# Reordering the queues of a transform stage: raw loads, gates, mirrors and the first tile table

## The chip, the core and the metric

The kernel runs on one core of a Trainium2 chip. The metric is the device time of one execution in microseconds, compared as the median of several runs.

## The reference

```python
X = np.fft.fft(np.fft.fft(x, axis=1), axis=2).real        # x: 8 x 3072 x 256
x = X.reshape(8 * 3072, 256)
xn = x / (norm(x) + 1e-6); en = emb / (norm(emb) + 1e-6)   # 8 experts
logits = xn @ en.T / tau; e = argmax(logits); gate = softmax(logits)[e]
y = gate * (relu(x @ w1[e]) @ w2[e])                       # w1 256x1024, w2 1024x256
logits2 = y @ w_gate; e2 = argmax(logits2); gate2 = softmax(logits2)[e2]
out = gate2 * (relu(y @ v1[e2]) @ v2[e2])
```

## The kernel before

The program has a transform stage (eight batches of 3072 rows) and an experts stage (two layers of 103 tiles of 256 tokens). All engines have their own queue, written by hand, and meet by semaphores; nothing is scheduled for them.

**A batch of the transform.** VectorE adds and subtracts the input `xin` for each half `h` of the features (`butterflies`, L599) into planes of `arena`. TensorE multiplies these with `fm` in six pairs of classes through three banks `vbank` (`first_transform`, L849), ScalarE copies the banks to `vt` (L980). Then TensorE multiplies `vt` with `rowm` in twelve row tiles through `rbank` (`second_transform`, L884), and ScalarE copies them to `ab` (L1011). From `ab` VectorE makes half of each output row and its router logits (`combine`, L674, four quarters; `route`, L685, four parts), and ScalarE the other half, which is its mirror image (`mirror`, L997), the squares for the norm (`square`, L992), their roots (L1035), the exponentials of the gates (`gate_exps`, L963) and the token number of each record. POOL then scatters 24 slots of finished records `yrec` to DRAM by expert (L577). `yrec` is a ring of five quarters of six slots.

**Weights beside it.** In each batch one expert's first-layer weights are split into a high and a low half: SP loads eight raw pieces (L403), ScalarE makes `high` (L954), VectorE `low` (L597), SP stores both (L417, L421). Pieces 4 to 7 are the second matrix; TensorE also turns them between the halves (`turn_weights`, L824, L833) and multiplies them with the second router (`gate_weights`, L837, L845), whose result is split too: `wg_high` (L990), `wg_low` (`gate_low`, L669, L672; called the gate split here), stored by `gate_columns` (L426, L431).

**Order around the change.** `raw`, `high` and `low` have four buffers; piece n + 4 is loaded after piece n is stored. SP stores one piece, loads the x of the next batch, then goes on; `gate_columns` comes at a batch's end. ScalarE makes `high` of pieces 4 to 7 behind pairs 0 to 3 of the first half, and those of the next batch behind pairs 2 to 5 of the second. Mirrors and squares of a quarter lie between row tiles from tile 6 on; the last two quarters, the root and the tokens end the batch. VectorE does the `combine` and `route` of batch b inside the second half's butterflies of b + 1, at numbered places (`between`). POOL waits for the whole batch's mirrors.

**Into the experts.** VectorE makes a table of the first 15 tiles (`table_begin`, `table_end`) from `fill`, the rows of each expert so far (seven batches); SP waits for it and for the scatters of those batches, then loads the first tile. TensorE turns it after row tile 9 of batch 7 (L1433) and goes on to the first up projection (L1451).

## Time and profile before

| | us |
|---|---|
| median of 3 runs (2770.04 to 2770.32) | 2770.29 |
| profiled execution | 2776.64 |
| its span | 2774.9 |
| PE busy (96% of the span) | 2661.3 |
| DVE busy (46%) | 1283.0 |
| ACT busy (42%) | 1161.7 |
| POOL busy (23%) | 636.2 |

PE is TensorE's matmuls, DVE VectorE, ACT ScalarE, POOL GpSimd, SPq the queue from which SyncE starts transfers. Busy time is a mean over the span: the transform fills the first 450 us, the experts the rest. A wait is put down to the engine or transfer whose semaphore came last.

### The profile page before, as it was taken

The page shows a single profiled execution, that of the slowest core. Times are in us where ns is not written, and L with a number is a line of the kernel's source. Part 1 is how long each engine was busy: PE and PEld are TensorE (multiplying, and loading weights), DVE is VectorE, ACT ScalarE, POOL GpSimd, SP SyncE. Part 2 cuts the span into 40 slices and gives each one's busy share as a digit, 9 for nine tenths or more (in the row PEclk, how much of TensorE's full clock was granted, in tenths as well). Part 3 has the DMA queues.
Part 4 walks back from the last instruction along what each step waited for, and adds up shares of the span by engine and source line. Part 5 has one row for each costly group of instructions (what it writes and reads, how often), then busy time and mean ns, then how long its engine had stood idle before and what let it go on. Part 6 is the DMA issues. An engine that isn't in the chain of part 4 may idle for free. (4 is left out here: it accounts for less than half of the span.)

```text
span 2774.9 us, 62957 instructions
## 1 busy us (share of the span) xinstructions
PE 2661.3 (96%) x22942; PEld 2416.6 (87%) x22942; DVE 1283.0 (46%) x3886; ACT 1161.7 (42%) x2463; POOL 636.2 (23%) x645
## 2 busy tenths in 40 slices
PE   6788887999999999999999999999999999999998
PEld 5777777999999999999999899999999999999997
DVE  8888883544444444444444443233233333332332
ACT  3654654444444434344344333333333334333332
POOL 2456554311111111111111111111111111111111
PEclk9998999999999999999999999999999999999999
DMA  9678865567545363535534142662522514163320
GB/s 294 175 205 237 231 177 187 155 219 259 192 164 183 94 250 97 181 113 171 189 109 162 52 140 78 220 246 83 204 69 75 204 47 140 47 246 112 100 86 29
DMA packets 253656, 431.58 MB, mean 156 GB/s; under 512 B 41742, under 2 KB 193059, under 8 KB 238628
## 3 DMA queue, kind: packets, MB, share of 16 engines
q1 hardware_dynamic: 225028, 351.62, 40.0%
q0 software_dynamic: 28320, 75.94, 8.0%
q8 instruction: 183, 3.00, 0.5%
q14 instruction: 125, 1.02, 0.1%
HBM read 768.41 MB, written 133.29 MB: 325 GB/s over the span
## 5 line engine op out<-in xcount | busy, mean ns | idle before, releaser
L1275 DVE SCALAR_TENSOR_TENSOR hT_low<-vbank,hT_high 128x512 bf16<-128x512 f32 (+1 forms) x412 | 276.4, 671 | 1133.6 <-ACT hT_high L1391 1133.6
L1422 ACT ACTIVATE yr<-rbank,meta 128x264 f32<-128x264 f32 (+1 forms) x206 | 98.3, 477 | 766.5 <-PE midbank L1477 743.9
L1253 POOL DMA_INDIRECT records<-yr,idx x199 | 193.5, 972 | 947.6 <-DVE idx L1333 809.6
L1253 POOL DMA_INDIRECT out<-yr,idx x199 | 193.5, 972 | 931.1 <-ACT yr L1422 887.0
L1475 PE MATMUL rbank<-down_high,hT_low 128*128 128x264 bf16 (+1 forms) x1648 | 385.5, 279 | 0.0
L1275 DVE SCALAR_TENSOR_TENSOR hT_low<-rbank,hT_high 128x512 bf16<-128x512 f32 (+1 forms) x412 | 277.2, 673 | 234.2 <-ACT hT_high L1391 234.1
L1477 PE MATMUL rbank<-down_low,hT_high 128*128 128x264 bf16 (+1 forms) x1648 | 382.0, 272 | 0.0
L1454 PE MATMUL vbank<-xT_low,up_high 128*128 128x256 bf16 (+1 forms) x1648 | 376.7, 272 | 0.0
L1454 PE MATMUL rbank<-xT_low,up_high 128*128 128x256 bf16 (+1 forms) x1648 | 376.5, 272 | 0.0
L1456 PE MATMUL vbank<-xT_top,up_low 128*128 128x256 bf16 (+1 forms) x1648 | 371.7, 269 | 0.0
L1456 PE MATMUL rbank<-xT_top,up_low 128*128 128x256 bf16 (+1 forms) x1648 | 371.7, 269 | 0.0
L1391 ACT ACTIVATE hT_high<-rbank 128x512 fp32r<-128x512 f32 (+1 forms) x412 | 240.0, 583 | 306.7 <-PE rbank L1456 306.7
L1475 PE MATMUL midbank<-down_high,hT_low 128*128 128x264 bf16 (+1 forms) x1536 | 356.7, 277 | 0.0
L1477 PE MATMUL midbank<-down_low,hT_high 128*128 128x264 bf16 (+1 forms) x1536 | 355.8, 272 | 0.0
L1391 ACT ACTIVATE hT_high<-vbank 128x512 fp32r<-128x512 f32 (+1 forms) x412 | 240.1, 583 | 261.8 <-PE vbank L1456 261.6
L1451 PE MATMUL vbank<-xT_high,up_high 128*128 128x256 f32 (+1 forms) x1648 | 293.1, 300 | 3.0 <-DVE xT_low L1264 1.7
L1451 PE MATMUL rbank<-xT_high,up_high 128*128 128x256 f32 (+1 forms) x1648 | 292.4, 299 | 0.0
L577 POOL DMA_INDIRECT records<-yrec,dest x192 | 229.7, 1196 | 224.1 <-DVE yrec L743 124.3
L1472 PE MATMUL rbank<-down_high,hT_high 128*128 128x264 f32 (+1 forms) x1648 | 248.4, 293 | 1.0 <-issue 1.0
L1451 PEld LDWEIGHTS vbank<-xT_high,up_high 128*128 128x128 f32 x1648 | 220.3, 189 | 10.0 <-issue 2.5
L1451 PEld LDWEIGHTS rbank<-xT_high,up_high 128*128 128x128 f32 x1648 | 219.4, 189 | 4.3
L1472 PE MATMUL midbank<-down_high,hT_high 128*128 128x264 f32 (+1 forms) x1536 | 216.0, 283 | 0.0
(229 smaller groups left out, 4377.7 us busy)
## 6 DMA issues: line engine op xcount, KB each, us to landing
up_high<-w_high SPq DMA_DIRECT2D x206, 1024.0 KB
down_high<-w_high SPq DMA_DIRECT2D x103, 1056.0 KB
up_low<-w_low SPq DMA_DIRECT2D x206, 512.0 KB
down_high<-w_high SPq DMA_DIRECT2D x103, 1024.0 KB
down_low<-w_low SPq DMA_DIRECT2D x103, 528.0 KB
down_low<-w_low SPq DMA_DIRECT2D x103, 512.0 KB
xt<-records SPq DMA_DIRECT2D x192, 258.0 KB, 3.2
raw<-in_weights SPq DMA_DIRECT2D x66, 249.0 KB, 3.2
```

Of the source, the lines that this page charges most:

```text
L577: pool.indirect_dma_start(records[0], bass.IndirectOffsetOnAxis(dest[:, b % 2 * SLOTS + s:b % 2 * SLOTS + s + 1], 0), buffered(b, s), None ...
L1253: pool.indirect_dma_start(target, bass.IndirectOffsetOnAxis(idx[:, u % 4, s:s + 1], 0), yr[:, u % 4, s, lead:lead + width], None, bounds_c ...
L1275: nc.vector.scalar_tensor_tensor(hT_low[:, u % 2, 2 * i:2 * i + 2, 0:w], hbank[i][:].rearrange("p (c t) -> p c t", c=2)[:, :, 0:w], 0.0, h ...
L1391: nc.scalar.activation(hT_high[:, u % 2, 2 * i:2 * i + 2, 0:w], hbank[i][:].rearrange("p (c t) -> p c t", c=2)[:, :, 0:w], ACT.Relu).then_ ...
L1422: y = nc.scalar.activation(yr[:, u % 4, s, 0:step_w], ybank[s][:, 0:step_w], ACT.Copy, scale=meta[:, u % 4, s, 0:1])
L1451: nc.tensor.matmul(h, up_high[:, u % 2, at:at + P], xT_high[:, c, 0:w], start=(f == 2 * i and c == 0), stop=False, skip_group_check=True)
L1454: nc.tensor.matmul(h, top_half(up_high[:, u % 2, at:at + P]), xT_low[:, c, 0:w], start=False, stop=False, skip_group_check=True)
L1456: done = nc.tensor.matmul(h, up_low[:, u % 2, at:at + P], xT_top[:, c, 0:w], start=False, stop=(c == 1), skip_group_check=True)
L1472: nc.tensor.matmul(y, hT_high[:, u % 2, c, rows], down_high[:, u % 2, cols], start=(c == 0), stop=False, skip_group_check=True)
L1475: nc.tensor.matmul(y, hT_low[:, u % 2, c, rows], top_half(down_high[:, u % 2, cols]), start=False, stop=False, skip_group_check=True)
L1477: done = nc.tensor.matmul(y, top_half(hT_high[:, u % 2, c, rows]), down_low[:, u % 2, cols], start=False, stop=(c == FC - 1), skip_group_c ...
```

## The change

- `raw` has six buffers; a load (of piece n + 6) goes out ahead of the stores of piece n. SP handles four pieces in a row, then loads x of that half; `gate_columns` follows the first four pieces and x.
- ScalarE: in the row phase only squares lie between copies. The next batch's first bank copy is followed by the last squares and the root, its second by the mirror of quarter 0, its third by the exponentials, then `high` of pieces 4 to 7; the mirrors of quarters 1 to 3 lie behind `w2_turned` and pairs 0 and 1 of the second half. Each mirror writes its quarter's tokens. For batch 7 the mirrors lie in the first three tiles of the experts. The middle row is copied whole to `ab_mid`; one square serves both rows of a pair, as before.
- VectorE: `route` part 2 moves from behind L646 to the place right behind part 1, part 3 from behind L655 to that behind L639.
- POOL waits for mirrors by quarter.
- The first table counts six batches (`fill_early`).

```diff
 WCH = 512
 DEPTH = 4
-MIRROR_LAG = 4
+RAWS = 6
+EARLY_BATCHES = 6
 RING = 5
...
+        raw = [sb(f"raw{i}", [P, WCH], f32) for i in range(RAWS)]
...
-        MB = 4 + 4 + 1 + 2
+        MB = 3 * 4 + 1
...
+            return raw[n % RAWS], raw_in[n % RAWS], 16 * (n // RAWS + 1)
 
         def transform_sync(sp):
...
-                            if n < 4:
-                                sp.dma_start(dst[:, n * WCH:(n + 1) * WCH], src).then_inc(split_stored[buf], 16)
-                            else:
-
-                                dst = dst[:, W2:WIDE].rearrange("p (c n) -> p c n", n=GW)
-                                sp.dma_start(dst[:, 2 * (n - 4):2 * (n - 3), E:GW],
-                                             src.rearrange("p (c n) -> p c n", n=DIM)).then_inc(split_stored[buf], 16)
-                        if not (last and n + DEPTH >= QP):
-                            load_raw(b, n + DEPTH)
+                    n = 8 * b + q
+                    buf = n % DEPTH
+                    sp.wait_ge(low_done, n + 1)
+                    if q >= 4:
+                        sp.sem_inc(pieces_begun, 1)
+                        sp.wait_ge(w2_crossed, b * 4 + (q - 3))
+                    if n + RAWS < 8 * B:
+                        load_raw(n + RAWS)
+                    for dst, src in ((w_high[0], high[buf][:].bitcast(f32)), (w_low[0], low[buf][:])):
+                        dst = dst[:, b:b + 1, :].rearrange("p e n -> p (e n)")
+                        if q < 4:
+                            sp.dma_start(dst[:, q * WCH:(q + 1) * WCH], src).then_inc(split_stored[buf], 16)
+                        else:
+
+                            dst = dst[:, W2:WIDE].rearrange("p (c n) -> p c n", n=GW)
+                            sp.dma_start(dst[:, 2 * (q - 4):2 * (q - 3), E:GW],
+                                         src.rearrange("p (c n) -> p c n", n=DIM)).then_inc(split_stored[buf], 16)
...
-            for n in range(DEPTH):
-                load_raw(0, n)
+            for n in range(RAWS):
+                load_raw(n)
...
-            def batch_loads(b):
+            for b in range(B):
                 for h in range(2):
-                    split_pieces(b, (4 * h,), False)
-
-                    sp.wait_ge(x_used[h], b + 1)
-                    following = x[b + 1:b + 2, :, :] if isinstance(b, int) else x[bass.ds(b + 1, 1), :, :]
-                    load(h, following.rearrange("o n m -> (o n) m"))
-                    split_pieces(b, range(4 * h + 1, 4 * h + 4), False)
-            batch_loads(0)
-            for b in range(1, B - 1):
-                batch_loads(b)
-                gate_columns(b - 1)
-            split_pieces(B - 1, range(8), True)
-            gate_columns(B - 2)
+                    split_pieces(b, range(4 * h, 4 * h + 4))
+                    if b + 1 < B:
+
+                        sp.wait_ge(x_used[h], b + 1)
+                        load(h, x[b + 1, :, :])
+                    if b and h == 0:
+                        gate_columns(b - 1)
             for i in range(DEPTH):
                 sp.wait_ge(split_stored[i], 32 + 32 * (B * QP // DEPTH))
             sp.wait_ge(table_ready, 1)
             for k in range(RING):
-                sp.wait_ge(scattered[k], len(range(k, 4 * (B - 1), RING)) * (16 * QUARTER))
+                sp.wait_ge(scattered[k], len(range(k, 4 * EARLY_BATCHES, RING)) * (16 * QUARTER))
...
-                pool.wait_ge(mirrored, b * MB + MB)
                 pool.wait_ge(routing, b * RT + RT)
                 pool.sem_inc(stores_begun, 1)
                 for s in range(SLOTS):
+                    if s % QUARTER == 0:
+                        k = s // QUARTER
+                        pool.wait_ge(mirrored, b * MB + 3 * (k + 1) + (k == 3))
...
                                             view(w8, 2 * P, [(8 * P, 3), (P, 2), (1, P)]), ALU.subtract))
+                between(7)
...
                 add(nc.vector.tensor_tensor(g, b_[1], b_[3], ALU.add))
-                between(7)
                 low_part(batch, 4 * h + 1)
...
                                                        ALU.mult, ALU.add))
-                between(8)
                 low_part(batch, 4 * h + 2)
...
@@ -776,15 +771,16 @@
                         route(b, 0)
                     if n == 6:
                         route(b, 1)
+                        route(b, 2)
                     if n == 7:
-                        route(b, 2)
-                    if n == 8:
                         route(b, 3)
                 butterflies(1, b + 1, b * (2 * BF) + 3 * BF, between)
             for b in range(B - 1):
                 finish(b)
+                if b == EARLY_BATCHES - 1:
+                    nc.vector.tensor_copy(fill_early[:], fill[:])
             dve.wait_ge(slots_built, SLOT_STEPS)
-            table_begin(dve, 0, 0, fill)
+            table_begin(dve, 0, 0, fill_early)
             gate_low(B - 1)
             table_end(dve, 0, 0)
...
-                    for pair in range(6):
-                        act.wait_ge(v_ready, b * 12 + (h * 6 + pair + 1))
-                        lead, other = CLASS_PAIRS[pair]
-                        nc.scalar.activation(view(vt[h][:], lead * 2 * P, [((other - lead) * 2 * P, 2), (1, 2 * P)]),
-                                             view(vbank[pair % 3][:], 0, [(2 * P, 2), (1, 2 * P)]), ACT.Copy).then_inc(v_evacuated, 1)
-                        if 0 <= pair - 2 * h < 4:
-                            high_ahead(b, h, pair - 2 * h, last)
...
+            def norms(b):
+
+                act.wait_ge(squared, b * SQ + SQ + 2)
+                nc.scalar.activation(norm[:].rearrange("p (i s) -> p i s", s=2),
+                                     sumsq[:, :, None].to_broadcast([P, ROWTILES, 2]), ACT.Sqrt).then_inc(norms_ready, 1)
+                act.wait_ge(norms_ready, 2 * b + 1)
+                nc.scalar.activation(norm[0:1, SLOTS - 1:SLOTS], sumsq_mid[:], ACT.Sqrt).then_inc(norms_ready, 1)
+
+            def mirror(b, k):
...
+                act.wait_ge(combined, b * CB + 2 * k + 2)
+                r = held(b, k * QUARTER)[0]
+                y = yrec[:, r, 0, :]
+                nc.scalar.activation(view(y, REC + 1, [(2 * REC, 3), (HALF - 1, 2), (1, HALF - 1)]),
+                                     view(y, HALF, [(2 * REC, 3), (1 - HALF, 2), (1, HALF - 1)]), ACT.Copy).then_inc(mirrored, 1)
+                nc.scalar.activation(view(y, REC, [(2 * REC, 3), (DIM - 1, 2)]),
+                                     view(y, 0, [(2 * REC, 3), (DIM - 1, 2)]), ACT.Copy).then_inc(mirrored, 1)
+                nc.scalar.activation(yrec[:, r, :, TOKEN], token_ids[:, k * QUARTER:(k + 1) * QUARTER],
+                                     ACT.Copy, bias=float(b * SEQ)).then_inc(mirrored, 1)
+                if k == 3:
+                    act.wait_ge(mirrored, b * MB + 12)
+                    nc.scalar.activation(view(buffered(b, SLOTS - 1)[0:1, :], 0, [(HALF, 2), (1, HALF)]),
+                                         view(ab_mid[0:1, :], 0, [(1, 2), (1, HALF)]), ACT.Copy).then_inc(mirrored, 1)
...
+            def body(b):
+                for pair in range(6):
+                    evacuate_pair(b, 0, pair)
+                    if b and pair == 0:
+                        for i in range(9, 12):
+                            square(b - 1, i)
+                        square_mid(b - 1)
+                        norms(b - 1)
+                    if b and pair == 1:
+                        mirror(b - 1, 0)
+                    if b and pair == 2:
+                        gate_exps(b - 1)
+                    if pair >= 3:
+                        high_part(8 * b + 1 + pair)
+                high_part(8 * b + 7)
+                evacuate_mid_v(b, 0)
+                act.wait_ge(ab_used, b + 1)
+                for n in range(4):
+                    act.wait_ge(w2_crossed, b * 4 + (n + 1))
+                    nc.scalar.activation(w2_turned[:, :, 2 * n * P:2 * (n + 1) * P],
+                                         rbank[n % 3][:].rearrange("p (c f) -> p c f", c=2), ACT.Copy).then_inc(w2_evacuated, 1)
+                if b:
+                    mirror(b - 1, 1)
+                for pair in range(6):
+                    evacuate_pair(b, 1, pair)
+                    if b and pair < 2:
+                        mirror(b - 1, 2 + pair)
+                    if pair >= 2 and b + 1 < B:
+                        high_part(8 * b + 6 + pair)
+                evacuate_mid_v(b, 1)
                 act.wait_ge(wg_ready, b + 1)
                 act.wait_ge(wg_stored, b * 32 + 32)
                 nc.scalar.activation(wg_high[:], wg_bank, ACT.Copy).then_inc(wg_high_done, 1)
-
...
                 for i in range(ROWTILES):
                     act.wait_ge(rows_ready, b * ROWTILES + i + 1)
                     nc.scalar.activation(ab[:, i, :, :].rearrange("p s c -> p (s c)"), rbank[i % 3][:, 0:2 * NCOL],
                                          ACT.Copy).then_inc(rows_evacuated, 1)
-                    if last and i == 9:
+                    if b == B - 1 and i == 9:
                         turned_x(act, 0)
-                    if i >= 2 + lag and (i - 2 - lag) % 3 == 0:
-                        mirror((i - 2 - lag) // 3)
+                    if i >= 6:
+                        square(b, i - 6)
                 act.wait_ge(mid_row_ready, b + 1)
-                nc.scalar.activation(ab_mid[:], midbank[0:1, HALF + 1:NCOL], ACT.Copy).then_inc(mid_row_evacuated, 1)
-                if last:
-                    relu(act, 0, 0)
-                for k in range((ROWTILES - lag) // 3, 4):
-                    mirror(k)
-                if last:
...
+                nc.scalar.activation(ab_mid[:], midbank[0:1, 0:NCOL], ACT.Copy).then_inc(mid_row_evacuated, 1)
+                for i in range(6, 9):
+                    square(b, i)
+
+            for n in range(4):
+                high_part(n)
+            for b in range(B):
+                body(b)
+            relu(act, 0, 0)
+            for i in range(9, 12):
+                square(B - 1, i)
+            square_mid(B - 1)
+            relu(act, 0, 1)
+            norms(B - 1)
+            relu(act, 0, 2)
+            relu(act, 0, 3)
+            turned_x(act, 1)
+
+            def leftover(u):
+
+                if u == 0:
+                    gate_exps(B - 1)
+                    mirror(B - 1, 0)
+                if u == 1:
+                    mirror(B - 1, 1)
+                    mirror(B - 1, 2)
+                if u == 2:
+                    mirror(B - 1, 3)
+            experts_scalar(act, leftover)
```

On ScalarE, at the start of batch 2's first half; L1035 or L974 is the root, L965 or L953 the exponentials, L980 or L1001 bank copies, L954 or L949 `high`. Before:

```order
L1035 ACT_TABLE_LOAD
L1035 ACTIVATE norm<-sumsq 128x22
L1037 ACTIVATE norm<-sumsq 128x2
L1041 ACTIVATE yrec<-token_ids 128x12 x2
L980 ACTIVATE vt<-vbank 128x512
L954 ACTIVATE high<-raw 128x512
L980 ACTIVATE vt<-vbank 128x2x256
L954 ACTIVATE high<-raw 128x512
L965 ACT_TABLE_LOAD
L965 ACTIVATE expd<-shifted 128x192
L980 ACTIVATE vt<-vbank 128x2x256
L954 ACTIVATE high<-raw 128x512
```

With the change:

```order
L974 ACT_TABLE_LOAD
L974 ACTIVATE norm<-sumsq 128x24
L977 ACTIVATE norm<-sumsq_mid 1x1
L1001 ACTIVATE vt<-vbank 128x2x256
L986 ACTIVATE yrec<-yrec 128x3x254
L988 ACTIVATE yrec<-yrec 128x3x2
L990 ACTIVATE yrec<-token_ids 128x6
L1001 ACTIVATE vt<-vbank 128x2x256
L953 ACT_TABLE_LOAD
L953 ACTIVATE expd<-shifted 128x192
L1001 ACTIVATE vt<-vbank 128x512
L949 ACTIVATE high<-raw 128x512
```

The root moves behind the first bank copy and the last squares (both just ahead of these rows), the mirror of quarter 0 (L986, L988, L990) comes in, and `high` goes from ahead of the exponentials to behind them.

On VectorE, in the second half's butterflies of batch 3, which carry the routing of batch 2; L731 to L735 (L726 to L730) are route part 2, L738 (L733) begins part 3, L597 (L593) is `low`. Before:

```order
L728 CAST dest<-first 128x24
L597 TENSOR_TENSOR low<-raw,high 128x512
L637 TENSOR_TENSOR tsum<-wsum 128x768
L639 TENSOR_TENSOR arena<-wsum 128x6x128
L645 TENSOR_TENSOR tsum<-wsum 128x384
L646 TENSOR_TENSOR tsum<-wsum 128x384
L731 TENSOR_SCALAR rnorm<-norm 128x24
L733 RECIPROCAL top<-rnorm 128x24
L735 TENSOR_TENSOR shifted<-shifted,top 128x192
L597 TENSOR_TENSOR low<-raw,high 128x512
L652 TENSOR_TENSOR arena<-tsum 128x384
L653 TENSOR_TENSOR arena<-tsum 128x384
```

With the change:

```order
L723 CAST dest<-first 128x24
L726 TENSOR_SCALAR rnorm<-norm 128x24
L728 RECIPROCAL top<-rnorm 128x24
L730 TENSOR_TENSOR shifted<-shifted,top 128x192
L593 TENSOR_TENSOR low<-raw,high 128x512
L633 TENSOR_TENSOR tsum<-wsum 128x768
L635 TENSOR_TENSOR arena<-wsum 128x6x128
L733 TENSOR_REDUCE gsum<-expd 128x24
L735 TENSOR_SCALAR rnorm<-gsum 128x24
L738 RECIPROCAL yrec<-rnorm 128x12 x2
L642 TENSOR_TENSOR tsum<-wsum 128x384
L643 TENSOR_TENSOR tsum<-wsum 128x384
```

Part 2 is now ahead of `low` of piece 4, part 3 ahead of L642.

On SP, around the x load of the first half. Before:

```order
L421 DMA w_high<-high 128x2x256
L421 DMA w_low<-low 128x2x256
L403 DMA raw<-in_weights 128x512
L431 DMA w_high<-wg_high 128x8x8
L431 DMA w_low<-wg_low 128x8x8
L417 DMA w_high<-high 128x512
L417 DMA w_low<-low 128x512
L403 DMA raw<-in_weights 128x512
L444 DMA xin<-in_x 128x8x128
```

With the change:

```order
L403 DMA raw<-in_weights 128x512
L419 DMA w_high<-high 128x512
L419 DMA w_low<-low 128x512
L444 DMA xin<-in_x 128x8x128
L444 DMA xin<-in_x 128x6x128
L444 DMA xin<-in_x 128x2x128
L444 DMA xin<-in_x 128x3x128
L444 DMA xin<-in_x 128x5x128
L431 DMA w_high<-wg_high 128x8x8
L431 DMA w_low<-wg_low 128x8x8
L403 DMA raw<-in_weights 128x512
```

x now stands behind the fourth piece instead of the first, and the gates behind x and ahead of piece 4.

## Rows read from the trace of the kernel before

**Rows 1.** Windows, one batch: us, busy of PE, PEld, DVE, ACT, POOL, clock, DMA.
```profile
232.95:285.39 52.44, 43.60 (x274) 39.68 (x274) 45.08 (x78) 29.50 (x83) 31.51 (x26) 0.90 0.81 229
```

**Rows 2.** Waits of PE, 60 to 460 us: total, times, longest.
```profile
PE vbank L863 <- ACT vt L980: 23.4, 14, 2.5
PE rbank L893 <- ACT vt L980: 19.6, 6, 4.5
PE rbank L893 <- ACT ab L1011: 11.6, 7, 2.5
PE vbank L1433 <- DMA xt<-records: 10.8, 1, 10.8
```

**Rows 3.** Waits of DVE between the gate splits of batches 0 and 6.
```profile
DVE wg_low L672 <- ACT wg_high L990: 17.9, 6, 4.0
DVE low L597 <- ACT high L954: 11.2, 12, 3.1
DVE yrec L682 <- ACT ab L1011: 8.1, 12, 1.4
DVE place L721 <- PE mbank L910: 2.1, 6, 0.4
```

**Rows 4.** Timeline of ACT: start, us, operation, [idle before, releaser].
```profile
238.33 1.28 ACT L1035 ACT_TABLE_LOAD   x1
239.63 0.22 ACT L1035 ACTIVATE norm<-sumsq 128x22 f32<-128x22 f32 x1
...
245.40 0.36 ACT L965 ACTIVATE expd<-shifted 128x192 f32<-128x192 f32 x1 [1.95 <-DVE shifted L735]
...
246.14 0.62 ACT L954 ACTIVATE high<-raw 128x512 fp32r<-128x512 f32 x1
...
266.85 0.63 ACT L954 ACTIVATE high<-raw 128x512 fp32r<-128x512 f32 x1 [8.92 <-DMA raw<-in_weights]
```

**Rows 5.** Timeline of DVE: gate splits (L672), and one batch's path to L655.
```profile
65.70 0.22 DVE L672 TENSOR_TENSOR wg_low<-mbank,wg_high 128x64 bf16<-128x64 f32 x1
...
223.21 0.23 DVE L672 TENSOR_TENSOR wg_low<-mbank,wg_high 128x64 bf16<-128x64 f32 x1 [2.46 <-ACT wg_high L990]
...
241.18 0.69 DVE L597 TENSOR_TENSOR low<-raw,high 128x512 bf16<-128x512 f32 x1 [0.56 <-ACT high L954]
...
245.00 0.36 DVE L735 TENSOR_TENSOR shifted<-shifted,top 128x192 f32<-128x192 f32 x1
...
246.82 1.95 DVE L655 SCALAR_TENSOR_TENSOR arena<-tsum,wsum 128x384 f32<-128x384 f32 x4
...
381.05 0.23 DVE L672 TENSOR_TENSOR wg_low<-mbank,wg_high 128x64 bf16<-128x64 f32 x1 [3.21 <-ACT wg_high L990]
```

**Rows 6.** Timeline of PE: rows at two clocks, batch 7, first up projection.
```profile
269.53 5.06 PE L893 MATMUL rbank<-rowm,vt 128*128 128x137 f32 x24 [3.41 <-ACT vt L980]
275.97 8.93 PE L893 MATMUL rbank<-rowm,vt 128*128 128x137 f32 x72 [1.39 <-ACT ab L1011]
...
406.55 2.09 PE L833 MATMUL rbank<-ident,raw 128*128 128x128 f32 x16 [0.30 <-PE midbank L879]
...
419.01 3.73 PE L845 MATMUL mbank<-wg,ab 128*128 128x8 f32 x32
...
450.65 0.62 PE L1451 MATMUL vbank<-xT_high,up_high 128*128 128x256 f32 x3 [1.30 <-ACT ab L1011]
```

**Rows 7.** Windows: the start, a quiet stretch for DMA, rows of batch 7.
```profile
24.00:28.00 4.00, 0.00 (x0) 0.00 (x0) 4.00 (x9) 0.00 (x0) 0.00 (x0) 1.00 0.98 349
236.00:249.00 13.00, 9.26 (x66) 7.98 (x65) 11.80 (x25) 10.89 (x29) 0.86 (x1) 1.00 0.17 61
424.00:428.00 4.00, 4.00 (x23) 4.00 (x22) 0.19 (x1) 1.00 (x3) 3.08 (x4) 0.60 0.28 100
```

**Rows 8.** Timeline of POOL: first and last of batch 3's 24 scatters.
```profile
250.48 1.17 POOL L577 DMA_INDIRECT records<-yrec,dest  x1 [13.61 <-DVE yrec L743]
...
286.95 0.97 POOL L577 DMA_INDIRECT records<-yrec,dest  x1 [0.30 <-issue]
```

141 lines of the change are left out of this document (44 added, 97 removed).

## The prediction

> **What bounds the kernel now.** I read the busy time of one batch first [rows 1]. Of 52.4 us TensorE is busy 43.6 and VectorE 45.1, so neither is full, and what is lost between them is waiting. Then TensorE's waits through the transform [rows 2]: 23.4 us before bank fills of the first transform and 19.6 before the second, both for ScalarE's copies out of PSUM, 11.6 for its copies of row tiles, and one of 10.8 us for the first record tile. VectorE's waits come next [rows 3]: between the gate split of batch 0 and that of batch 6 it stands 39.3 us, 17.9 of them for the gate copy `wg_high` and 11.2 for `high`. The timeline of ScalarE [rows 4] says why it is late: it is not short of time (29.5 us busy in a batch), it is blocked in order. `high` stood 8.92 us for a raw piece, with bank copies queued behind it, and the 1.28 us table load for the root, behind all mirrors and squares, comes before the first bank copy of the next batch. After the transform TensorE hardly waits, so only the transform counts; everything after the first up projection keeps its length.
>
> **The period.** I count from gate split to gate split (`wg_low`, once a batch on VectorE) [rows 5]: from 65.70 to 381.05 us are 315.35 us, six batches of 52.56. Less the 39.3 us of waits [rows 3], VectorE's own work is 276.05 / 6 = 46.0 us. The change removes none of it (the copy `fill_early`, 8 columns, once, I cost at 0.1 us and leave out), so 46.0 is the floor.
>
> What it takes away:
> - Raw pieces. Six buffers, and each load ahead of the stores of its turn, put a batch's first piece in SBUF well before ScalarE asks, where it stood 8.92 us [rows 4]. The bank copies behind it are on time; the 19.6 us before the second transform [rows 2] and the `high` part of VectorE's waits (11.2) [rows 3] go. I price extra loads in flight at nothing: total bytes are the same and there is a stretch of 13 us at DMA share 0.17 [rows 7] in each batch. Without that cover the transfers themselves bound (a rival, below).
> - Gates ahead of the pieces 4 to 7. ScalarE's wait for `wg_stored`, and with it VectorE's 17.9 us [rows 3], goes.
> - Mirrors out of the row phase. Only squares, about 0.4 us a tile, remain between row copies, and TensorE takes 8.93 / 9 = 0.99 us a tile [rows 6]; so its 11.6 us [rows 2] and VectorE's 8.1 us for `ab` [rows 3] go. In the next batch the first bank copy comes ahead of the last squares and of the root, so the 23.4 us [rows 2] go as well. Their ScalarE time is moved, not saved; four short token copies and the table loads stay within its idle 23 us.
>
> What it adds or leaves:
> - The 2.1 us for ranks in six batches [rows 3], 0.35 each, stay.
> - A new wait. `route(b, 2)` now stands ahead of the batch's `low` of piece 4, and ScalarE's `high` of that piece stands behind the exponential that waits for this route step. VectorE may go on at 245.28 (0.28 us into the 0.36 us `shifted`), but `high` would end at 246.14 + 0.62 = 246.76 [rows 4, 5]: 1.45 us with nothing else to do, against 0.56 today [rows 5]. It could be nothing if the engines drift apart, or about 2.5 us if ScalarE comes late; I take 1.45, since exactly that chain (exponential, bank copy, `high`) stands in the rows.
> - TensorE's second half transform. It needs `arena` after the four L655 steps, which end at 248.77, 25.56 us after the gate split at 223.21 [rows 5]; 1.92 of that is waits. With 0.35 + 1.45 of waits and route step 3 (0.95 us) moved ahead of it, it ends 26.4 us after. TensorE will be there some 3.5 us early and stand. That costs nothing in itself.
>
> So 46.0 + 0.35 + 1.45 = 47.8 us a batch. The other loop is TensorE's: half transform 10.1 (419.01 less 406.55 + 2.09, less a 0.3 us handoff), handoffs 0.3, gates 3.7 [rows 6], rows and middle row 12.5, the next first pairs 5.0, ranks 1.3, then VectorE's 11.7 from ranks to the end of L655 (the steps between, as the timeline has them, with the new wait): 44.6 us. At full clock it is shorter. Between 47.8 and 49.3 I take **48.2**. Six batches: 289.2, gain **26.2 us**.
>
> The Trainium skill (ScalarE: Activation LUTs, What ACT_TABLE_LOAD costs) speaks against packing both table loads between bank copies: it adds a drain to each load, about 2.66 us in all. Here the load at 238.33 lasts 1.28 us and the root starts at 239.63 [rows 4], so the trace disagrees; by the rule the sum would be 14 us less gain.
>
> **The tail.** From the gate split of batch 6 (381.05) to the first up projection (450.65) are 69.6 us [rows 5, 6]. After: 26.4 to L655, half transform and handoffs 10.4, gates 3.7, 96 row records at full clock 11.9, turning the first tile 0.6, middle row 0.6, 0.4 for the last row copy, and at the low clock 1.6 (the four us at clock 0.60, where TensorE was busy throughout [rows 7]) + 0.7: 56.3. Gain **13.3 us**. Its core is the 10.8 us for `xt` [rows 2]: with a table from six batches SP no longer waits for batch 6's 24 scatters. What is next late is the table itself, done about a microsecond after the gates; the tile is wanted at row tile 9, some 9 us on, so it has room.
>
> **The start.** Two more raw loads (256 KB each) go ahead of `fm`, `rowm` and `w_gate`, in a queue that is full (349 GB/s at share 0.98 [rows 7]); TensorE begins when `w_gate` lands. 0.52 MB at that rate: **+1.5 us**, undamped, since VectorE never waits again before 65.70.
>
> **POOL.** It now starts once quarter 0 is mirrored and the gates are in, and the later mirrors lie well ahead of it. 24 scatters span 250.48 to 286.95, 1.59 us apart [rows 8]. The ring of five quarters makes the last combine of the next batch wait for scatter 18: it starts 27.3 us after the gate split now (250.48 less 223.21) and by the moved steps some 22.7 after it then; 22.7 + 18 x 1.59 + about 3 to land = 54.3, wanted at 47.8 + 9.3 (VectorE's steps ahead of that combine) = 57.1. Hidden, by 2.8 us; if the scatters slow to 1.75 us apart, just so. In the experts stage three leftover mirrors of 1.1 to 1.5 us lie on a ScalarE that is half idle: nothing.
>
> **Sum.** -26.2 - 13.3 + 1.5 = -38.0. The profiled execution took 2776.6, so 2738.6; its like for the median of the runs shown, 6.3 us lower (2770.3), is **2732.3 us**.
>
> **Rivals.**
> 2. The transfers bind. DMA share is 0.81 of 52.4 us [rows 1], 42.5 us of full work a batch. If SP's later x loads and the scatters only trade places, the period stays 52.6 and only the tail gains: -13.3 + 1.5, **2758**. Against: 42.5 is below 47.8, and the quiet 13 us. 0.08.
> 3. Better: ScalarE runs ahead so that `low` does not wait, and the clock holds: 46.35 a batch, -37.3 - 14.5 + 1.5 = -50.3, **2720**. For: it is only order. Against: exponential and `high` are in one queue. 0.10.
> 4. The root and exponential tables cost ScalarE the drain after all (the rule above): +2.3 a batch, **2746**. Against: the row. 0.03.
> 5. Slower. x of the second half is issued behind piece 7 (`low` some 30 us after the gate split) instead of behind piece 4, with 12 transfers ahead of it. VectorE wants it 47.8 after; I expect it at 38 to 40 (1.6 MB of x and the last stores in 8 us, at some 250 GB/s beside the scatters). It decides from 54.5 on, where six late batches eat start and tail: landed at 56, the period is 56, 6 x 3.4 = 20.6 longer, less 11.8: **2779**. For: a raw piece was seen 9 us late [rows 4] behind x. Against: it has 17 us for them. 0.04.
> The forecast itself has 0.58.
>
> **Numbers.** The range must reach the better and the two dearer cases in part: 2718 to 2754 leaves out the lower half of rival 3, most of rival 2 and rival 5. About 0.2% (5.5 us) is what a measurement can tell from no change; all cases but the fifth are faster by more, part of rival 2 could shrink: faster 0.94, same 0.02, slower 0.04.
>
> **What would show it.** Gate splits 47.5 to 49 us apart with no wait ahead of them; no `high` waiting for DMA; one wait of VectorE near 1.5 us at `low` of piece 4; TensorE waiting some 3 us for L655 and not for `vt` or `ab`; no wait for `xt`; a start 1.5 us later. Wrong it would be if VectorE waits for `xin` or for scatters, or if the period is over 50.

## The result: about half of the gain

| | us |
|---|---|
| before, median of 5 runs (2764.58 to 2770.32) | 2770.04 |
| after, median of 5 runs (2741.10 to 2749.80) | 2748.49 |
| ratio, with its 95% interval | 0.9924 (0.9911 to 0.9936) |
| profiled execution after (before: 2776.64) | 2749.20 |
| its span (before: 2774.9) | 2747.2 |

Faster, by 21.5 us in the medians (0.8%, and the interval leaves out 1), where 38.0 were forecast. The two profiled executions differ more, by 27.4 us (27.7 in the spans), since that of before lay 6.6 us above its median and that of after only 0.7. The traces explain the 27.7. The other 6 us lie between profiled executions and medians: I took 6.3 us off the profiled time to forecast the median, as for the kernel before, and the kernel after needed only 0.7.

The same stretches in both traces:

| stretch | before | after | change | forecast |
|---|---|---|---|---|
| start to the gate split of batch 0 | 65.70 | 65.94 | +0.24 | +1.5 |
| six batches, to the gate split of batch 6 | 315.35 | 294.15 | -21.20 | -26.2 |
| tail, to the first up projection | 69.60 | 56.69 | -12.91 | -13.3 |
| from there to the end of the span | 2324.25 | 2330.42 | +6.17 | 0 |
| sum | 2774.9 | 2747.2 | -27.70 | -38.0 |

So of 10.3 us that were forecast and did not come, 6.2 are in the experts stage, which I had called unchanged, 5.0 in the batches and 0.4 in the tail; the start gave 1.3 back.

**The batches.** First the windows view, one batch from its first `vbank` to the next batch's, which answers to [rows 1]:

```profile
221.50:269.21 47.71, 42.80 (x275) 39.08 (x274) 44.97 (x78) 30.64 (x85) 33.22 (x25) 0.93 0.82 245
```

This batch, one of the shorter ones, takes 4.7 us less with the same busy time of VectorE (44.97 us against 45.08). Next the waits of VectorE from gate split 0 to gate split 6 (what waits, for what, us in total, times, longest), which answer to [rows 3]:

```profile
DVE low L593 <- ACT high L949: 10.9, 6, 2.1
DVE yrec L677 <- ACT ab L1044: 4.1, 7, 0.6
DVE place L716 <- PE mbank L906: 2.1, 3, 0.9
DVE yrec L677 <- DMA records<-yrec,dest: 1.7, 2, 1.0
```

They are 18.8 us where 39.3 stood. The wait for `wg_high` is gone, and what stands under `high` is the new wait at piece 4, six times 1.8, where I had 1.45. Less these waits VectorE's own work is 275.35 / 6 = 45.9 us a batch, the floor of 46.0 in the forecast. But the batches are not alike. These are the third and fourth gate split in VectorE's timeline (start, us, operation), to be read with [rows 5]; the others start at 65.94, 113.09, 260.95, 309.21 and 360.09:

```profile
162.58 0.22 DVE L667 TENSOR_TENSOR wg_low<-mbank,wg_high 128x64 bf16<-128x64 f32 x1
213.32 0.22 DVE L667 TENSOR_TENSOR wg_low<-mbank,wg_high 128x64 bf16<-128x64 f32 x1
```

The steps are 47.15, 49.49, 50.74 and 47.63 us, then 48.26 and 50.88: two long steps near 50.8, three of 47.2 to 48.3, and one between. The windows below show TensorE ahead of a long step (its gate matmuls at 155 us) and ahead of a short one (204 us). Columns: us, busy of PE, PEld, DVE, ACT, POOL, granted clock, DMA share, GB/s.

```profile
141.00:144.00 3.00, 2.50 (x6) 2.06 (x7) 3.00 (x7) 0.00 (x0) 2.39 (x3) 0.50 0.92 260
144.00:147.00 3.00, 3.00 (x8) 2.37 (x8) 2.97 (x4) 1.52 (x4) 2.39 (x3) 0.50 1.01 303
147.00:150.00 3.00, 3.00 (x16) 2.65 (x16) 2.96 (x3) 1.79 (x5) 2.69 (x2) 0.93 0.96 281
...
156.00:159.00 3.00, 3.00 (x23) 3.00 (x23) 3.00 (x7) 0.00 (x0) 2.39 (x3) 0.78 0.98 336
159.00:162.00 3.00, 3.00 (x14) 3.00 (x15) 3.00 (x8) 0.55 (x2) 2.38 (x3) 0.50 0.86 275
162.00:165.00 3.00, 3.00 (x17) 3.00 (x16) 3.00 (x5) 0.47 (x2) 2.48 (x2) 0.58 0.99 348
...
194.00:197.00 3.00, 3.00 (x12) 2.52 (x12) 3.00 (x5) 1.28 (x3) 2.39 (x3) 0.80 0.87 277
...
206.00:209.00 3.00, 3.00 (x28) 3.00 (x28) 3.00 (x7) 0.22 (x1) 2.27 (x2) 0.98 1.04 359
209.00:212.00 3.00, 3.00 (x15) 3.00 (x15) 3.00 (x7) 0.80 (x2) 2.34 (x2) 0.50 1.01 365
```

After its wait for `arena` TensorE runs at a granted clock of 0.50, which is 1.2 of its 2.4 GHz: from 141.5 until past 147 us in one batch, from 192.2 until past 194 in the other, after waits of 3.88 and 3.87 us. In the gate matmuls (behind a handoff of 0.3 us) and the first row tiles, where it is busy throughout, the clock falls to 0.50 again, for some 7 us in the one and 3 in the other (the mean clocks of these windows, read as a mixture of 1.00 and 0.50). Ahead of a long step the row tiles are late, VectorE waits up to 0.6 us in each of three `combine` (L677) and 0.9 for ranks, and the next batch's first `vbank` begins 11.3 us after the gate split instead of 8.2. That is rival 1 in part: the wait lowers the clock as it says, but the late rows lie in the second fall, which has only that handoff ahead of it and is short in some batches and long in others.

**TensorE's waits**, 60 to 460 us, the waits view; they answer to [rows 2]:

```profile
PE vbank L860 <- DVE arena L651: 26.5, 7, 3.9
PE rbank L830 <- ACT ab L1028: 3.0, 7, 0.4
```

These two lead the view. The waits for `vt`, 43.0 us, and those for `ab` ahead of row tiles, 11.6, are gone, as is that for `xt`. In their place stands the wait for L651 (L655 before), 3.8 us a batch where I forecast 3.5.

**The experts.** All of the 6.2 us is lost by tile 98: 5.1 between the turning of tiles 1 and 4, the other 1.1 net of some 1.6 around the next table's sum (last section). These are ScalarE, VectorE and TensorE in tile 3, from their timelines:

```profile
443.45 0.84 ACT L986 ACTIVATE yrec<-yrec 128x762 f32<-128x762 f32 x1
...
445.42 0.58 ACT L1410 ACTIVATE xT_high<-vbank 128x512 fp32r<-128x512 f32 x1
```

```profile
446.03 0.69 DVE L1292 TENSOR_TENSOR xT_low<-vbank,xT_high 128x512 bf16<-128x512 f32 x1 [1.75 <-ACT xT_high L1410]
...
451.01 0.39 DVE L213 TENSOR_SCALAR tsteps<-twide,tcol,slots 24x88 f32<-24x88 f32 x1
```

```profile
451.45 0.74 PE L236 MATMUL mbank<-tsteps,slots 24*1 24x176 f32 x2 [2.28 <-DVE tsteps L213]
452.12 1.22 PE L1478 MATMUL vbank<-xT_high,up_high 128*128 128x256 f32 x4
```

Two leftover mirrors of batch 7 take ScalarE from 443.45 to 445.31 and stand ahead of the router's exponential and of `xT_high`. VectorE waits 1.75 us for that, its table steps (L213) end so much later, and TensorE waits 2.28 us. In the kernel before the same sum shows no wait: its matmul starts at 483.30, the last step having ended at 483.24. Then the clock falls, by the windows view:

```profile
448.00:452.00 4.00, 1.72 (x13) 0.83 (x10) 3.12 (x19) 0.85 (x2) 3.08 (x4) 0.90 0.30 107
452.00:456.00 4.00, 4.00 (x19) 3.20 (x19) 0.26 (x1) 0.60 (x1) 3.08 (x4) 0.50 0.80 233
456.00:460.00 4.00, 4.00 (x28) 3.43 (x27) 2.31 (x12) 1.19 (x2) 3.09 (x4) 0.74 0.34 124
```

A 2.3 us wait and, by these rows, some 7 us at half clock: 5.1 us in this trace, behind mirrors that I had costed at nothing. How much of it is theirs, the experiments say.

### The profile page after: what moved, and what is told of

The parts are those of the page before. It is cut to its first block and busy times, and to the rows that moved or that the text cites. A ratio compares the mean times of both kernels' runs of the same rounds, so it can differ in the third digit from the quotient of the medians.

```text
span 2747.2 us, 63062 instructions
## 1 busy us (share of the span) xinstructions
PE 2667.2 (97%) x22942; PEld 2421.1 (88%) x22942; DVE 1283.3 (47%) x3887; ACT 1169.8 (43%) x2479; POOL 643.5 (23%) x645
## 5 line engine op out<-in xcount | busy, mean ns | idle before, releaser
L574 POOL DMA_INDIRECT records<-yrec,dest x192 | 238.5, 1242 | 187.3 <-issue 97.4
```

The lines of the kernel that those rows point to most:

```text
L574: pool.indirect_dma_start(records[0], bass.IndirectOffsetOnAxis(dest[:, b % 2 * SLOTS + s:b % 2 * SLOTS + s + 1], 0), buffered(b, s), None ...
```

## The experiments

The kernel before ran beside the experiments in each of four series and took 2783.01, 2767.73, 2781.80 and 2775.22 us (median of 7 to 9 runs each), so its own time moves by 15 us between series, and with it what any version gains over it: the changed kernel itself ran only in two series with the kernel before at 2770.04 and 2767.73, where it gained 21.5 and 21.2 us. I therefore compare the experiments by their own medians with the change's 2746.51 and 2748.49, and above all by stretches of the trace.

| run | median us | ratio to before in its series (95%) | mean gate-split step |
|---|---|---|---|
| change, again | 2746.51 | 0.9923 (0.9900 to 0.9945) | 48.06 |
| mirrors later | 2744.41 | 0.9863 (0.9848 to 0.9878) | 49.09 |
| `high` of piece 4 first | 2730.10 | 0.9807 (0.9793 to 0.9820) | 46.69 |
| seven batches | 2754.76 | 0.9898 (0.9883 to 0.9913) | 48.72 |
| both of the first two | 2728.09 | 0.9801 (0.9787 to 0.9814) | 46.64 |
| four raws | 2743.70 | 0.9919 (0.9889 to 0.9949) | 48.07 |
| gates last | 2747.02 | 0.9928 (0.9903 to 0.9953) | 48.14 |
| mirrors in rows | 2751.59 | 0.9937 (0.9914 to 0.9959) | 49.34 |
| raws as before | 2748.83 | 0.9875 (0.9857 to 0.9893) | 49.67 |
| raws and gates as before | 2749.46 | 0.9879 (0.9864 to 0.9894) | 49.66 |
| all of SP as before | 2743.63 | 0.9884 (0.9867 to 0.9900) | 49.07 |
| four edits | 2721.74 | 0.9787 (0.9773 to 0.9801) | 46.70 |

**The change again.**

> The changed kernel as it is, for a base on the same chip as the others of this call. The median of the first comparison was 2748.5, its ratio to the kernel before 0.9924; in the call of the first four experiments the kernel before took 2783.0 instead of 2770.0. Theory: the changed kernel does not move with it (2746 to 2750), and the kernel before is the one whose time varies. Rival: both move together, the ratio stays 0.992.

2746.51 us: of the changed kernel's five and four runs eight lie in 2744 to 2750 (one at 2741). The run does not decide between theory and rival, since the kernel before was near its first value too (2767.73) and the ratio is the same; the changed kernel was not run in a series where the kernel before was slow. What matters more is the trace: with nothing altered, the six steps are 48.85, 48.49, 47.59, 48.02, 47.67 and 47.71 us, mean 48.06, none near 50.8. VectorE waits 0.6 us in all for `ab` and the span is 5.0 us shorter, all of it ahead of the first up projection. So the long steps are no property of the program: they differ between two executions of it, here on two occasions and perhaps two chips. Rows of the waits of VectorE in this run, gate split 0 to 6:

```profile
DVE low L593 <- ACT high L949: 9.5, 6, 1.8
DVE yrec L677 <- DMA records<-yrec,dest: 2.4, 3, 1.2
DVE yrec L677 <- ACT ab L1044: 0.6, 1, 0.6
```

**The leftover mirrors.**

```diff
-                leftover(u)
+                if u == 0:
+                    leftover(u)
                 if 1 <= u <= NT:
                     ...
                     nc.scalar.activation(high2[k % 3][:], raw2[k % 3][:], ACT.Copy).then_inc(high2_done, 1)
+                if u:
+                    leftover(u)
                 act.wait_ge(y_ready, u + 1)
```

> The change, with the leftover mirrors of the experts stage (three of quarter 1, three of quarter 2, four of quarter 3) moved behind the piece's `high` of their tile, so ahead of the router's exponential and of the turned x they no longer stand. Theory: these mirrors (1.9 us at 443.45) delayed `xT_low`, the router and the table's steps, TensorE waited 2.28 us at the sum of steps (L236) and then ran at half clock for some 8 us. Expected: no wait at L236 for the second part of the first table, the experts stage 5 us shorter (2330.4 to about 2325), first up projection unchanged at 417, total 2743.5. Rival (the clock falls there anyway, or the table is late for another reason): the wait stays at 1 us or more, the stage stays over 2328, total 2748.

2744.41 us. From the first up projection to the end are 2325.7 us instead of 2330.4, and of the wait at L236 in this tile 0.2 us are left:

```profile
450.76 0.45 PE L236 MATMUL mbank<-tsteps,slots 24*1 24x176 f32 x2 [0.23 <-DVE tsteps L213]
```

The six steps are as long as in the profiled change (49.09). So the mirrors cause the wait, as the theory has it. The fall of the clock is another matter. In the run with gates last, below, the mirrors stand where the change has them and TensorE waits as long, yet the clock behind it is 1.00, and from the first up projection to the end are 2325.7 us there too:

```profile
450.65 0.45 PE L236 MATMUL mbank<-tsteps,slots 24*1 24x176 f32 x2 [2.29 <-DVE tsteps L213]
```

```profile
450.65:454.65 4.00, 4.00 (x33) 3.37 (x34) 1.27 (x7) 1.19 (x2) 2.92 (x3) 1.00 0.75 211
```

All traces together (us; the last column is TensorE's time from turning tile 3 to turning tile 4):

| trace | wait at L236 | clock in the 4 us behind | tile 3 to 4 |
|---|---|---|---|
| change, change again, four raws, all of SP as before | 2.3 | 0.50 | 17.7 |
| seven batches, raws as before | 2.3 | 0.58, 0.62 | 16.2, 16.3 |
| `high` first, gates last, raws and gates as before, mirrors in rows | 2.3 | 1.00 | 14.6 |
| mirrors later, both, four edits | 0 to 0.2 | 1.00 | 12.2 to 12.6 |
| kernel before | 0 | 1.00 | 12.5 |

The mirrors cost 2.1 us in each of the ten traces that have them there, and the clock behind the same wait another 3.1 us in four of them, 1.6 in two and nothing in four.

**`high` of piece 4 ahead of the exponential.**

```diff
-                    if b and pair == 2:
-                        gate_exps(b - 1)
-                    if pair >= 3:
+                    if pair == 2:
+                        high_part(8 * b + 4)
+                        if b:
+                            gate_exps(b - 1)
+                    if pair > 3:
                         high_part(8 * b + 1 + pair)
```

> The change, with ScalarE's `high` of piece 4 ahead of the gates' exponential instead of behind it. Theory: VectorE sets the period, and its wait of 1.4 to 2.1 us at `low` of piece 4 goes; gate splits 66 to 360 us in 49.0 less 1.8 = 47.2 us steps, the first up projection 6 x 1.8 + 1.5 = 12 us earlier (405), total 2736.5. Rival (TensorE's loop at partly half clock sets it): VectorE waits for `ab` instead, the period falls by 0.6 us at most, the first up projection 4 us earlier (413), total 2744.5.

2730.10 us, 6 us below the theory. VectorE has no wait for `high` left, and the mean step falls to 46.69: by 2.3 us against the change's first trace, more than the 1.8 us of the wait, and by 1.4 against its second, less than the 1.6 of the wait there. TensorE's own wait for L651 is now 2.1 us at most. The first up projection comes 12.7 us earlier than in the first trace and 7.7 earlier than in the second. 3.0 us of the gain over both lie behind it, where the clock did not fall (table above); by that table this need not be the edit's doing. VectorE sets the period in this kernel, and a wait of VectorE is also one of TensorE.

**Both.**

> The change with both edits: leftover mirrors behind the piece's `high`, and `high` of piece 4 ahead of the gates' exponential. Theory: they add up, 12 + 5 us: first up projection at 405, experts stage 2325, total 2731.5. Rival: only the mirrors' 5 us and 4 of the other, 2739.5.

2728.09 us, against 2730.10 for the second edit alone: they add up less than forecast. The traces say why: behind the second edit alone the clock had not fallen in tile 3, so that moving the mirrors takes only the wait away (14.6 and 12.6 us from tile 3 to 4). The first up projection is at the same place (404.14 and 404.13), held in both by a wait that the change did not have, 2.3 us with the second edit alone and here, in TensorE's waits to 440 us:

```profile
PE vbank L1483 <- DMA up_low<-w_low: 2.6, 1, 2.6
```

The first tile's weights are now late, since SP waits for the table, whose last steps stand behind the last gate split (387.83 us).

**The table from seven batches.**

```diff
-EARLY_BATCHES = 6
+EARLY_BATCHES = 7
...
-            table_begin(dve, 0, 0, fill_early)
+            table_begin(dve, 0, 0, fill)
```

> The change, with the first table from seven batches again (as before). Theory: the tail's gain is this alone: TensorE waits 9 to 12 us for `xt`, the tail from gate split 6 to the first up projection is 68 to 70 us instead of 56.7, the first up projection at 429 to 430, total 2760.5 (12 more). Rival (the tail got shorter by the earlier scatters of the moved mirrors): the tail is under 63 us, total under 2755.

2754.76 us, the rival's total. The wait for the scatters is back, but smaller than the 10.8 us of [rows 2]:

```profile
420.07 1.11 PE L1460 MATMUL vbank<-ident,xt 128*128 128x128 f32 x4 [7.10 <-DMA xt<-records]
```

The tail is 65.9 us (425.33 less 359.42). So 9.2 of the tail's 12.9 us are the six batches. The remaining 3.7 may be the earlier scatters and ScalarE's order; no run shows which. The tail lies between what the theory (68 to 70) and the rival (under 63) had.

**The three parts of the period, undone one at a time.** Four raw buffers instead of six (`RAWS = 4`):

> The change with four raw buffers instead of six; each load still stands ahead of the stores of its turn. Theory of the prediction: it is the pair of more buffers and earlier loads that puts a piece in SBUF in time. With four, piece n + 4 is asked for when `low` of piece n is done; the first piece of the next batch is then asked for at the turn of piece 4, some 20 us before ScalarE wants it, so little should come back: at most 1 us a batch of `high` waits, first up projection 417 to 423, total 2748 to 2754. And the start falls by up to 1.5 us if the two more loads ahead of the gate weights are what moved it (it moved 0.24). Rival (six buffers carry the whole raw term): waits for raw of 3 us or more a batch return, total over 2765.

2743.70 us, mean step 48.07: nothing comes back. TensorE waits 12.4 us for `w_gate` instead of 13.5, and the gate split of batch 0 lies at 65.65 against 66.69 for the change in the same series: the two further loads may cost 1.1 us at the start, but with six buffers the start itself lies anywhere from 65.24 to 67.11 us.

Gate columns behind pieces 4 to 7 (`if b and h == 1`):

> The change with the gate columns of the last batch stored behind pieces 4 to 7 again. Theory: ScalarE waits again for `wg_stored` at the gate copy, and VectorE for `wg_high`, 2.5 to 3 us a batch (17.9 us before), gate splits 51.5 to 52 us apart, total 2764. Rival (with the raw loads ahead, SP is early enough anyway): the gate splits stay 49 us apart, total 2749.

2747.02 us, mean step 48.14. (The step behind the six is 45.66 us, against 42.79 in the change again, with VectorE waiting 1.6 us for `ab` and 0.9 for ranks: that batch is a long one.) ScalarE's waits between 66 and 385 us:

```profile
ACT wg_high L1041 <- DMA w_low<-wg_low: 36.6, 6, 7.3
```

ScalarE waits longer for `wg_stored` than in the kernel before (23.3 us by the same view), and it costs nothing, as VectorE has no wait for `wg_high` in the six steps: in the changed kernel it comes to the gate split 5 us behind the last gate matmul (213.3 and 208.0 us), and the copy has until then. That wait was no cause.

Mirrors of quarters 0 to 2 in the row phase again:

```diff
-                    if b and pair == 1:
-                        mirror(b - 1, 0)
...
-                if b:
-                    mirror(b - 1, 1)
...
-                    if b and pair < 2:
-                        mirror(b - 1, 2 + pair)
+                    if b and pair == 0:
+                        mirror(b - 1, 3)
...
                     if i >= 6:
                         square(b, i - 6)
+                    if b < B - 1 and i in (6, 9, 11):
+                        mirror(b, i // 3 - 2 if i < 11 else 2)
```

> The change with the mirrors of quarters 0 to 2 in the row phase of their own batch again (behind row copies 6, 9 and 11), those of quarter 3 at the next batch's second half. Theory: about 1.2 us of ScalarE each between row copies; TensorE waits again for `ab` and the first bank copies are late again, 2 to 3 us a batch, the gate splits 51 to 52 us apart, total 2762 to 2768. Rival (ScalarE has slack in the rows, the gain came from raw pieces and gates alone): gate splits within 0.5 of 49, total 2751.

2751.59 us, mean step 49.34. VectorE's waits in the six steps have

```profile
DVE yrec L677 <- ACT ab L1040: 7.1, 12, 1.1
```

and 1.2 us for `ab_mid`, together 8.3 us where the change had 0.6 in one trace and 4.1 in the other. It is the only one of the three whose median lies above both of the change's, by 5.1 us in its own series and 3.1 against the first comparison, where I expected 13 to 20.

**The parts of SP, undone together.** First four buffers and each load behind the stores, then the gates as well:

```diff
-                    if n + RAWS < 8 * B:
-                        load_raw(n + RAWS)
                     for dst, src in ((w_high[0], high[buf][:].bitcast(f32)), (w_low[0], low[buf][:])):
                         ...
+                    if n + RAWS < 8 * B:
+                        load_raw(n + RAWS)
```

> The change with the raw part wholly undone: four raw buffers and each load behind the stores of its turn. The two halves of the change were cheap to lose alone (four buffers: same time as the change; gates last: same time). Theory: what counts of the raw part is the load ahead of the stores; without it ScalarE waits again for raw pieces with bank copies behind, VectorE for `high`, about 2 us a batch (11.2 us in six batches before), gate splits 50 to 50.5 us apart, total 2757 to 2760. Rival (any one part of three is enough, the waits of before needed them all together): gate splits 48 to 49 apart, total 2745 to 2749.

> The change with raw loads and gate columns both as before, so only the order on ScalarE and VectorE (mirrors, squares, root, routing steps) and the early table are new. Theory: the late raw pieces push the stores and behind them the gate columns, the waits for `wg_stored` reach VectorE again: gate splits 51.5 to 52.5 apart, total 2764 to 2769 (only the tail's gain left). Rival (ScalarE's own order is what carried the gain): gate splits within 49 to 50, total under 2754.

2748.83 and 2749.46 us, with steps of 49.67 and 49.66. No wait for a raw piece appears in either trace, and VectorE waits only once for `wg_high`, 0.3 us in the second. Three steps of each are long (50.6, 50.9 and 50.9 in the first, 50.8, 50.4 and 50.7 in the second), and VectorE's waits for `ab` are 5.8 and 5.2 us. My theory of both runs failed. I then held it to be the place of x in SP's queue, which the change also moved, and put that back too, after which SP's order is the one of before:

```diff
-                    split_pieces(b, range(4 * h, 4 * h + 4))
+                    split_pieces(b, (4 * h,))
                     if b + 1 < B:
                         sp.wait_ge(x_used[h], b + 1)
                         load(h, x[b + 1, :, :])
+                    split_pieces(b, range(4 * h + 1, 4 * h + 4))
```

> The kernel of the run with raws and gates as before, with one thing more put back on SP: the x of each half of the next batch is loaded behind that half's first piece again, ahead of the stores and raw loads of its other three pieces (in the change it stands behind all four). SP's order is then the one of before; ScalarE's and VectorE's are those of the change, and so is the early table. Theory: this place of x is what carried the period, not the number of raw buffers, the raw load ahead of the stores or the place of the gates: a raw piece behind five x transfers (7.8 us of issue at 165.27 in the kernel before) comes late, ScalarE waits 5 us or more for it with bank copies behind, VectorE for `high` and, since the gate columns stand behind x too, for `wg_high`. Gate splits 51.5 to 52.5 us apart against 49.7 in the run this one differs from, VectorE waits over 20 us for `high` of pieces 0 to 3 and `wg_high` in six batches, total 2763 to 2770. Rival (ScalarE's order, squares, root and mirrors off its row phase, carried it): splits 49 to 50.2 apart, total 2748 to 2753.

2743.63 us, mean step 49.07: the rival, again. With SP as before and only ScalarE's, VectorE's and POOL's order and the early table new, the time is that of the change: the batches gain as much without SP's part. Whether SP's part alone would bring some of it was not run. ScalarE does wait for raw pieces here, between 66 and 385 us,

```profile
ACT high L950 <- DMA raw<-in_weights: 13.4, 10, 3.2
```

but in the kernel before, with the same order on SP, the same view gives

```profile
ACT high L954 <- DMA raw<-in_weights: 63.0, 18, 8.9
```

So most of the wait for raw pieces before was a consequence of the order on the other engines. The traces suggest how. In TensorE's timeline the first half transform of one batch before, and of one after:

```profile
240.77 0.67 PE L863 MATMUL vbank<-fm,arena 128*128 128x256 f32 x2 [1.60 <-ACT vt L980]
...
246.30 0.70 PE L863 MATMUL vbank<-fm,arena 128*128 128x256 f32 x2 [1.83 <-ACT vt L980]
...
248.71 2.10 PE L833 MATMUL rbank<-ident,raw 128*128 128x128 f32 x16 [0.30 <-PE midbank L879]
```

```profile
221.50 0.70 PE L860 MATMUL vbank<-fm,arena 128*128 128x256 f32 x2
...
233.43 1.50 PE L830 MATMUL rbank<-ident,raw 128*128 128x128 f32 x12 [0.30 <-PE midbank L875]
```

Before, it took from 232.95 to 248.71, 15.8 us, with a wait of 1.60 us for the bank copy behind the root and one of 1.83 for that behind the exponential, where ScalarE stood 1.95 us for `shifted` [rows 4]. After, it takes 11.9 us and has no wait. At its end TensorE turns piece 4 (L833), and SP must not store that piece until then (`w2_crossed`): SP's timeline has the store at

```profile
249.37 0.38 SPq L421 DMA_DIRECT2D w_high<-high  x1
```

26.2 us after the gate split. Over six batches it is 24.3 to 27.8 us in the kernel before, 20.8 to 24.0 with all of SP as before and the new order on ScalarE. Everything that stands behind this store on SP (x, the raw pieces, the gates) moves with it. Read together, these make a loop: late bank copies hold the store, the store holds the raw loads, the raw loads hold `high`, and `high` holds the next bank copies.

**A version that is faster than both.** Besides the two edits above, TensorE's sum of table steps goes behind the next tile's up projection (the second layer's tables too), and the table's end ahead of the last gate split, with its sums in `vbank[0]`, since `mbank` holds the gates by then.

```diff
                 if u + 1 < U:
                     up(pe, u + 1)
+                if u == 2:
+                    sum_steps(pe, 0, 1)
...
-                if u == 1:
-                    sum_steps(pe, 0, 1)
...
             table_begin(dve, 0, 0, fill_early)
+            table_end(dve, 0, 0, vbank[0])
             gate_low(B - 1)
-            table_end(dve, 0, 0)
```

> The change with four edits: leftover mirrors behind the piece's `high`; `high` of piece 4 ahead of the gates' exponential; TensorE's sums of table steps one up projection later than now; and the end of the first table ahead of the last gate split, its sums in a bank of their own. The first two together gave 2728.1. Theory: the wait for the first w_low of 2.6 us goes, since the table is ready at 382 instead of 388, and so do the waits of 2.5 and 0.4 us at L236 with up to 1.6 us at half clock behind each: 2720 to 2723. Rival (the first up projection is next held by something else, and the sums cost as much between up projection and ranks): 2727 to 2729.

2721.74 us, 24.8 and 26.8 us below the change's two medians. All waits of TensorE from 370 us on, of which a line stands for each over 0.3 us:

```profile
PE vbank L862 <- DVE arena L653: 1.7, 1, 1.7
PE vbank L1486 <- DVE xT_low L1297: 1.5, 1, 1.5
PE rbank L1507 <- issue: 1.0, 1, 1.0
```

No wait for weights or for table steps is left. From the first up projection (400.42) to the end are 2320.2 us, 4 less than before the change.

## Why the prediction was right in sign and wrong in size

- **The floor of 46.0 us a batch** (VectorE's own work): 45.9.
- **The new wait at `low` of piece 4**, 1.45 us: 1.8 on average, up to 2.1, and 1.6 on average in the second trace. Right in kind and a little short.
- **The ranks' 0.35**: 0.35. Not in the sum: 0.7 us for `ab` and 0.3 for scatters in this execution, 0.1 and 0.4 in the second. The scatters were to be hidden by 2.8 us, and a wait of VectorE for them was named as a sign of being wrong: it came, but it is small.
- **The period of 48.2**: 49.03 in the profiled execution, 48.06 in the second. The term was -26.2 and came out at -21.2 and -27.0. The mean hides that some batches are 3 us longer than others: rival 1, which I gave 0.17, is in part what happens in two or three of six batches of one execution and in none of the next. The 48.2 itself was picked between 47.8 and 49.3, and the traces lie over most of that stretch: that one of them is at 48.06 is luck as much as reasoning.
- **Raw pieces**: the waits went as forecast, the cause was wrong. Neither six buffers nor the early load was needed, nor the place of x.
- **Gates ahead of pieces 4 to 7**: the 17.9 us went, but not by this edit, without which they are gone too. ScalarE's wait may even grow.
- **Mirrors, squares, root, exponential**: the new order on ScalarE, with VectorE's and POOL's, is enough for the period. I read each wait of [rows 2, 3, 4] as having a cause of its own and gave each to the part of the change that names it. Undoing SP's parts, alone and together, brought none of the time back, so they were not separate causes.
- **TensorE's wait for L655's successor**, 3.5 us: 3.8. **The tail**, 13.3: 12.9, though the six batches make 9.2 of it, where I had 10.8 at its core.
- **The start**, +1.5: +0.24 in this pair, at most 1.1 by the run with four buffers.
- **The step that failed** is the one on the experts stage: "three leftover mirrors of 1.1 to 1.5 us lie on a ScalarE that is half idle: nothing". They cost 2.1 us in every trace, through a wait of TensorE, and with the fall of the clock behind it 5.1 in this one; only the wait was shown to go with them. The mean busy share says nothing of what stands behind them in the queue: `xT_high` and, through VectorE, a sum that TensorE takes in order.
- The Trainium skill (ScalarE: Activation LUTs, What ACT_TABLE_LOAD costs) adds a drain to each table load. In the new place, between bank copies, ScalarE's timeline after disagrees with it as the one before did:

```profile
225.73 1.28 ACT L974 ACT_TABLE_LOAD   x1
227.03 0.22 ACT L974 ACTIVATE norm<-sumsq 128x24 f32<-128x24 f32 x1
```

The load lasts 1.28 us and the root starts 0.02 us behind it; ahead of it the last read of the squares ends at 225.72, 0.01 us before the load. No time for a drain stands on either side.

Left open: which of the moves on ScalarE, VectorE and POOL carries how much. The mirrors of quarters 0 to 2 alone, with SP new, are 3 to 5 us; mirrors and SP both as before, the root and last squares ahead of the first bank copy, the earlier `high` of pieces 4 to 7 together, VectorE's routing steps at their old places and POOL's single wait for the mirrors were not run. The loop and its breaking by the two waits shown are read from the traces, not shown by a run with each undone. That the clock makes the long batches is argued from windows of two batches, and why it falls in one execution and not in the next is open; no run held the clock. Whether the changed kernel too is slower when the kernel before takes 2780 us was not measured.

## What to carry to other kernels

When the waits of one period may hang together through several queues, their sum may be credited to a change, but not to its parts: undo each part, and the parts together, before believing in any. A step parked on a half idle engine costs what is queued behind it, so look which of its followers feeds the busiest engine in order. And one trace is one execution: the same kernel's batches took 49.0 us in one trace and 48.1 in the next, and the same wait cost 2 us or 5, so set a difference of a few us between two versions beside the difference between two traces of one.

## What the runs showed of the hardware

The same wait has several prices. Behind TensorE's wait of 2.3 us at the sum of table steps in tile 3, in ten traces, the granted clock of the next 4 us is 0.50 in four, 0.58 and 0.62 in two and 1.00 in four, and the tile takes 17.7, 16.2 or 14.6 us. At the sum for the second layer's first table TensorE waits 2.5 us in the kernel before, after the change and in most experiments. From there to the next table's sum it takes 88.9 to 89.0 us in the kernel before and in the runs with `high` of piece 4 first, gates last and mirrors in rows, and 90.5 in both traces of the change and in the runs with mirrors later, four raws and all of SP as before. The windows around it, of the change and of the run with `high` first:

```profile
1520.00:1530.00 10.00, 7.48 (x55) 6.15 (x53) 5.11 (x33) 2.91 (x6) 1.94 (x2) 0.83 0.20 55
```

```profile
1504.00:1514.00 10.00, 7.48 (x69) 6.47 (x67) 6.33 (x35) 3.15 (x7) 1.94 (x2) 1.00 0.26 61
```

The clock also falls without a wait of more than 0.3 us just ahead: at 159 to 162 us, at the end of the 8-column gate matmuls and in the first row tiles, TensorE is busy 3.00 of 3.00 us at 0.50.
